# Expert layer's second batch: up weights loaded raw and split on the chip instead of read back split, and the gate's token sums moved later in TensorE's order

### What is the reference?

```python
def _moe_ref(x, w_in, w_out):
    h = x @ w_in                       # 512 -> 2048
    g = h * (1.0 / (1.0 + np.exp(-h)))
    return (g @ w_out).astype(np.float32)

def _moe2_ref(x, w_gate, w1, w2):      # 1536 tokens, 512, 8 experts of 1024
    logits = x @ w_gate
    logits = logits - logits.max()
    P = np.exp(logits)
    for _ in range(8):
        P /= P.sum(1, keepdims=True) + 1e-09
        P /= P.sum(0, keepdims=True) + 1e-09
        P *= N / E
    out = np.zeros((N, D), dtype=np.float32)
    for e in range(E):
        h = np.maximum(x @ w1[e], 0.0)
        out += P[:, e:e + 1] * (h @ w2[e])
    return out.astype(np.float32)

def reference(q, k, v, n_global, n_local, ...):
    attn_out = _attn_ref(q, k, v, n_global, n_local)   # 2 batches of 768 tokens, local and global keys
    x = attn_out.transpose(0, 2, 1, 3).reshape(B * S, H * D)
    x = _moe_ref(x, w_in, w_out)
    return _moe2_ref(x, w_gate, w1, w2)
```

### What does the change do?

The store of the split up weights and their reading back are taken out. From `FAST` on, each quad's raw weights are loaded, summed and split as in the steps before. The first three quads of `FAST` go through the ring of two raw buffers; all later ones through one further buffer, `fast_raw`, in the place of the third `fast_w` buffer, which moves. `next_fast_up(quad)` waits until the quad before has been split, then loads. In the steps from `FAST` on, the third quad's weights are split in the first quad's work, the fourth's in the third quad's, and the next step's first and second in the down product. In the step `GATE`, the matmuls that sum the gate's weights over tokens (`token_sums`) stand 9 to 12 matmuls later.

```diff
-        FAST_AT = (X_BYTES + 8 * PART, X_BYTES + 8 * PART + 2 * FT // 2 * 4 * 2 * P, G_END)
+        FAST_AT = [X_BYTES + 4 * PART + n * FT * 2 * P * 4 for n in range(3)]
         fast_w = [place(at, (f"fast_w{n}", [FT // 2, 2, 2 * P], F32R))[0][0] for n, at in enumerate(FAST_AT)]
+        (fast_raw,), _ = place(G_END, ("fast_raw", UP, F32))
...
+        RING_QUADS = FAST_QUAD + UP_BUFS
...
+        def raw_up(quad):
+            return up_raw[:, quad % RAWS, :, :, :] if quad < RING_QUADS else fast_raw[:]
...
                 def next_up(quad):
-                    sp.wait_ge(up_ready, len(PIECES) * (quad - RAWS + 1))
-                    if quad < FAST_QUAD:
+                    if quad < RING_QUADS:
+                        sp.wait_ge(up_ready, len(PIECES) * (quad - RAWS + 1))
                         load_up(quad)
-                    if quad - RAWS >= FIRST_KEPT:
-                        save_up(quad - RAWS)
+
+                def next_fast_up(quad):
+                    if quad < QUADS:
+                        sp.wait_ge(up_ready, len(PIECES) * quad)
+                        load_up(quad)
 
...
-                def load_fast_up(quad):
-                    if quad < QUADS:
-                        source = quad - FAST_QUAD + FIRST_KEPT
-                        sp.wait_ge(product, made[quad - UP_BUFS, "P4"])
-                        if quad - UP_BUFS < FAST_QUAD:
-                            sp.wait_ge(up_saved[quad % UP_BUFS], saved_up(quad - UP_BUFS))
-                        sp.wait_ge(up_saved[source % UP_BUFS], saved_up(source))
-                        sp.dma_start(up_hl[quad % UP_BUFS][:].rearrange("p c s k f -> p (c s k f)").bitcast(F32), up_kept[quad - FAST_QUAD]).then_inc(fast_up_in[quad % UP_BUFS], 16)
-
                 def load_fast_w(m):
                     e, k = divmod(m, 7)
                     if e < E:
                         if m < 3:
-                            sp.wait_ge(up_ready, len(PIECES) * FAST_QUAD)
+                            sp.wait_ge(xc_ready, SLOTS * len(turns))
+                            sp.wait_ge(up_ready, len(PIECES) * RING_QUADS)
                             sp.wait_ge(down_ready, FT * FAST)
                             sp.wait_ge(down_summed, 4 * PAIRS_KEPT)
-                            if m == 2:
-                                sp.wait_ge(dsum_ready, PAIRS_KEPT)
                         else:
                             sp.wait_ge(group_done, 2 * (m - 2))
...
                     if s == FAST - 1:
                         save_sums(s, 1)
-                        load_fast_up(FAST_QUAD)
                         next_down(tile + 6)
+                        next_up(quad + 6)
                         next_down(tile + 7)
                         save_pair(s, 2)
                         save_sums(s, 2)
-                        load_fast_up(FAST_QUAD + 1)
...
-                        load_fast_up(FAST_QUAD + 2)
+                        sp.wait_ge(dsum_saved, 16 * PAIRS_KEPT)
+                        next_fast_up(RING_QUADS)
                         for m in range(3):
                             load_fast_w(m)
...
                 for s in range(FAST, STEPS):
                     e, quad = s - FAST, s * FP
+                    if s > FAST:
+                        next_fast_up(quad + 3)
                     load_share(e + 1)
-                    for i in range(FP - 1):
-                        load_fast_up(quad + UP_BUFS + i)
+                    next_fast_up(quad + 4)
                     for k in range(7):
                         load_fast_w(7 * e + 3 + k)
-                        if k == 1:
-                            load_fast_up(quad + UP_BUFS + FP - 1)
+                        if k == 0:
+                            next_fast_up(quad + 5)
+                        elif k == 4:
+                            next_fast_up(quad + 6)
...
-                for n in range(QUADS - FAST_QUAD):
+                for s in range(FAST, STEPS):
+                    quad, n = s * FP, (s - FAST) * FP
                     mix_hidden(n)
+                    sum_up(quad + 3)
+                    for i in range(1, FP):
+                        mix_hidden(n + i)
+                    if s < STEPS - 1:
+                        for i in range(4, 7):
+                            sum_up(quad + i)
...
-                    if s < FAST:
-                        pe.wait_ge(up_ready, len(PIECES) * quad + PIECE_OF[w] + 1)
-                    else:
-                        pe.wait_ge(fast_up_in[quad % UP_BUFS], 16 * ((quad - FAST_QUAD) // UP_BUFS + 1))
+                    pe.wait_ge(up_ready, len(PIECES) * quad + PIECE_OF[w] + 1)
...
                             feed(j, t)
+                            if t == 2 and j - 1 in after_tile:
+                                after_tile[j - 1]()
                             if j == FT - 1 and t == len(banks) - 3:
                                 p1(s + 1, 0)
                             if j == FT - 1 and t == len(banks) - 2:
                                 p5(s + 1, 0)
-                        if j in after_tile:
-                            after_tile[j]()
...
                             if s == GATE and i == 1:
                                 turn_logits()
+                            if s == GATE and i == 3:
+                                token_sums(1)
                             if i > 0:
                                 p4(s * FP + i - 1)
                             if s == GATE and i == 2:
@@ -1121,8 +1118,8 @@
                                 turn_mix()
                             if s == GATE and i == 0:
                                 logits()
-                            elif s == GATE and i > 1:
-                                token_sums(i - 1)
+                            elif s == GATE and i == 3:
+                                token_sums(2)
...
@@ ScalarE
+                def fast_split(s, i, piece):
+                    if i == 0 and s > FAST:
+                        split_up(s * FP + 2, piece)
+                    elif i == 2:
+                        split_up(s * FP + 3, piece)
+
                 def fast_quad(s, i):
                     e = s - FAST
                     keep_p1(s, i)
                     if i > 0:
                         high(e, T1, i - 1)
                     keep_p5(s, i)
+                    fast_split(s, i, 0)
                     keep_u2(s, i)
                     high(e, O11, i)
+                    fast_split(s, i, 1)
                     keep_u3(s, i)
+                    fast_split(s, i, 2)
 
                 def fast_down(s):
                     e = s - FAST
                     high(e, T1, FP - 1)
                     for k in range(2, 7):
                         high(e, k, None)
+                        if k in (3, 6):
+                            for piece in range(len(PIECES)):
+                                split_up((s + 1) * FP + k // 3 - 1, piece)
...
```

More of the change, by code:

```diff
@@ L130, in mixture_kernel @@
         (totals,), _ = place(0, ("totals", [7, 2, HALF], F32))
-        (odd_share,), _ = place(X_BYTES + 4 * PART, ("odd_share", [2, HALF], F32))
+        (odd_share,), _ = place(X_BYTES - 2 * PART, ("odd_share", [2, HALF], F32))
         share = [even_share, odd_share]
@@ L135, in mixture_kernel @@
         (fast_l,), _ = place(G_AT, ("fast_l", [7, FT // 2, HALF], F32R))
-        FAST_AT = (X_BYTES + 8 * PART, X_BYTES + 8 * PART + 2 * FT // 2 * 4 * 2 * P, G_END)
+        FAST_AT = [X_BYTES + 4 * PART + n * FT * 2 * P * 4 for n in range(3)]
         fast_w = [place(at, (f"fast_w{n}", [FT // 2, 2, 2 * P], F32R))[0][0] for n, at in enumerate(FAST_AT)]
+        (fast_raw,), _ = place(G_END, ("fast_raw", UP, F32))
         (rows_out,), _ = place(EARLY_END - UP_BYTES, ("rows_out", [QB, DM], F32))
-        up_kept = nc.dram_tensor("up_kept", [E * FP, P, 2 * SLOTS * 2 * P], F32)
         down_kept = nc.dram_tensor("down_kept", [E, P, FT // 2, 2, 7 * 2 * P], F32)
@@ L230, in mixture_kernel @@
         stored = sem("stored")
-        up_saved = [sem(f"up_saved{i}") for i in range(UP_BUFS)]
         pair_saved = [sem(f"pair_saved{i}") for i in range(DOWN_BUFS // 2)]
@@ L240, in mixture_kernel @@
         mix_copied = sem("mix_copied")
-        fast_up_in = [sem(f"fast_up_in{i}") for i in range(UP_BUFS)]
         fast_w_in = [sem(f"fast_w_in{i}") for i in range(3)]
@@ L317, in mixture_kernel @@
         FAST_QUAD = FP * FAST
-        FIRST_KEPT = FP * GATE
+        RING_QUADS = FAST_QUAD + UP_BUFS
         FIRST_TILE = FT * GATE
@@ L358, in mix_of @@
             return t % WIDE * TB + t // WIDE
-        def saved_up(quad):
-            return 16 * ((quad - FIRST_KEPT) // UP_BUFS + 1)
         def pair_of(tile):
@@ L376, in acc @@
             return x_sb[:, 2 * (t // 3):2 * (t // 3) + 2, c * S + t % 3 * (DM // 2):c * S + (t % 3 + 1) * (DM // 2)]
+        def raw_up(quad):
+            return up_raw[:, quad % RAWS, :, :, :] if quad < RING_QUADS else fast_raw[:]
         def up_slot(quad, n):
```

(30 more changed lines are left out.)

### What does the profiler show before the change?

The page is one execution under the profiler, slowest core; times in us unless marked ns, Lnnn a source line. Parts: engine busy times, 40 slices in busy tenths (PEclk is TensorE's granted clock), DMA queues, the critical chain, the costliest instruction groups (busy, mean ns, idle before and its releaser), DMA issues.

```text
span 1370.8 us, 22616 instructions
## 1 busy us (share of the span) xinstructions
PE 1317.0 (96%) x8119; PEld 1246.1 (91%) x8119; DVE 879.6 (64%) x1506; ACT 578.5 (42%) x1155; POOL 497.1 (36%) x502
## 2 busy tenths in 40 slices
PE   9999999999999999989999999589999999999998
PEld 7899999999879898879989898589999999999998
DVE  8876687586787576656766576454655646464556
ACT  7974445263526353535445353232232414232232
POOL 6554030414273644444554522313241504233150
PEclk9999999999999999999999999889999999999999
DMA  9723121216496968777786967867777686778735
GB/s 330 237 80 108 47 77 47 79 46 242 173 328 234 367 259 333 286 278 274 302 318 262 355 238 246 290 241 252 261 224 248 205 273 234 267 265 238 265 105 170
DMA packets 138896, 311.31 MB, mean 227 GB/s; under 512 B 8000, under 2 KB 88224, under 8 KB 130592
## 3 DMA queue, kind: packets, MB, share of 16 engines
q1 hardware_dynamic: 138784, 309.82, 63.9%
HBM read 189.16 MB, written 120.64 MB: 226 GB/s over the span
## 4 chain that ended last, share of the span: by engine, by line
PE 77%; DMA 12%; DVE 4%; POOL 3%; SPq 2%; ACT 1%; issue 1%; ACTq 0%; POOLq 0%; DVEq 0%
PE bank L902 39%; PE bank L1011 13%; PE bank L971 10%; PE bank L968 10%; DMA fast_w<-down_kept 5%; DMA down_raw<-w_down 3%; DMA down_kept<-dsum_hl 2%; PE bank L818 2%; DVE up_hl L1710 2%; PE bank L801 2%; PE bank L785 1%; DMA up_hl<-up_kept 1%; DVE dsum_hl L1739 1%; SPq L511 1%; SPq L583 1%
## 5 line engine op out<-in xcount | busy, mean ns | idle before, releaser
L902 PE MATMUL bank<-xc_h,up_hl 128*128 128x384 f32 x2240 | 590.7, 337 | 30.1 <-DMA up_hl<-up_kept 18.5
L902 PEld LDWEIGHTS bank<-xc_h,up_hl 128*128 128x128 f32 x2240 | 408.5, 189 | 38.9 <-issue 20.2
L902 PE MATMUL bank<-xc_l,up_hl 128*128 128x384 f32 x1120 | 376.1, 336 | 0.0
L1011 PE MATMUL bank<-fast_h,fast_w 128*128 128x384 f32 x896 | 236.3, 339 | 8.1 <-DMA fast_w<-down_kept 8.1
L971 PE MATMUL bank<-down_hl,hid_h 128*128 128x512 f32 x768 | 238.0, 391 | 2.4 <-DVE down_hl L1715 2.3
L902 PEld LDWEIGHTS bank<-xc_l,up_hl 128*128 128x128 f32 x1120 | 211.5, 189 | 1.4
L1011 PEld LDWEIGHTS bank<-fast_h,fast_w 128*128 128x128 f32 x896 | 164.0, 189 | 10.4 <-DMA fast_w<-down_kept 10.4
L971 PEld LDWEIGHTS bank<-down_hl,hid_h 128*128 128x128 f32 x768 | 143.1, 188 | 31.6 <-DVE down_hl L1715 4.1
L1710 DVE TENSOR_TENSOR up_hl<-up_raw,up_hl 128x768 fp32r<-128x768 f32 x138 | 140.9, 1055 | 17.0 <-ACT up_hl L1231 15.1
L1011 PE MATMUL bank<-fast_l,fast_w 128*128 128x384 f32 x448 | 151.4, 338 | 0.0
L971 PE MATMUL bank<-down_hl,hid_l 128*128 128x512 f32 x384 | 149.9, 390 | 0.0
(11 more groups left out here) (160 smaller groups left out, 1777.4 us busy)
## 6 DMA issues: line engine op xcount, KB each, us to landing
up_kept<-up_hl SPq DMA_DIRECT2D x32, 1792.0 KB, 9.9
up_hl<-up_kept SPq DMA_DIRECT2D x32, 1792.0 KB, 8.7
fast_w<-down_kept SPq DMA_DIRECT2D x56, 1024.0 KB, 5.8
down_kept<-dsum_hl SPq DMA_DIRECT2D x32, 1024.0 KB, 6.1
up_raw<-w_up SPq DMA_DIRECT2D x48, 512.0 KB, 5.2
down_raw<-w_down SPq DMA_DIRECT2D x96, 256.0 KB, 3.2
down_kept<-down_hl SPq DMA_DIRECT2D x32, 512.0 KB, 5.6
v_sb<-vw SPq DMA_DIRECT2D x44, 256.0 KB, 4.5
```

Source lines behind the costliest of these rows:

```text
L902: mm = nc.tensor.matmul(ps[:, 0:HALF], a[quad % UP_BUFS][:, w, k, :], b[x][:, k, :], start=(n == 0 and not add), stop=(n == 5), skip_group ...
L1011: mm = nc.tensor.matmul(ps[:, 0:HALF], w[:, f, a, half * P:half * P + P], x[b], start=(f == 0 and a == b), stop=(f == FT // 2 - 1 and a == 1))
```

### How long did it take before?

| | before |
|---|---|
| median of 3 runs | 1368.22 us (1368.11 to 1374.45) |
| profiled execution, its own time | 1372.64 us |
| its span | 1370.8 us |
| TensorE busy | 1317.0 us (96%) |
| VectorE busy | 879.6 us (64%) |
| ScalarE busy | 578.5 us (42%) |
| GpSimd busy | 497.1 us (36%) |
| mean granted TensorE clock | 0.989 |
| memory read, written | 189.16 MB, 120.64 MB |

### Did it help?

Run time went up by 3.2%.

| | before | after |
|---|---|---|
| median | 1370.26 us (1368.11 to 1374.45) | 1413.77 us (1412.38 to 1416.25) |
| profiled span | 1370.8 us | 1412.4 us |
| TensorE busy | 1317.0 us | 1333.1 us |
| VectorE busy | 879.6 us | 987.1 us |
| ScalarE busy | 578.5 us | 635.6 us |

The ratio is 1.0316, with a 95% interval of 1.0283 to 1.0348: 43.5 us slower. Both kernels issue the same 8119 matmuls; after the change they take 16.1 us more busy time.

What follows compares the result with a forecast made beforehand. The prediction took TensorE to set the pace; its terms, -24 + 38 + 7 = +21 us, with a little off for sooner raw loads, gave 1386 us, range 1362 to 1398.

Steps and rivals of the forecast that it cites:

- Direction: Whole kernel: slower by over 0.5% at chance 0.72, within 0.5% at 0.10, faster by over 0.5% at 0.18.
- chain of waits: Second batch's eight expert steps: late T1, copy of P5, VectorE's second piece; 4.2 to 5.4 us a step, 38 in all.
- the first part: Each second-batch expert step: ScalarE casts late T1 before copying the third quad's P5, so TensorE waits 3.4 us.
- the second: Each second-batch expert step: VectorE's second piece follows three of its operations, so the fourth quad's P5 stands about 2 us more.
- the old hole: Second batch's first expert step: TensorE's 18.2 us wait for the fourth quad's split weights; most of it was to go.
- the gate's sums: TensorE's waits before the gate's weights are summed over tokens were to shrink from 4.6 to about 0.6 us.
- one step's cost: Added waits in one expert step of the second batch, put at 4.2 to 5.4 us.
- The down weights: In seven steps a down weight load behind the next quad's split ends about 2.2 us late: 7 us more.
- The load's latency: Second-batch steps, one raw buffer: the fourth quad's weights land 5.2 us after the third quad's split is done.
- The gain: Most of the first step's 18.2 us wait, 1.5 us of slow matmuls and shorter waits at the gate: 24 us together.
- The allowance for faster landings: Raw loads in the second batch may land sooner on emptier queues; a little was taken off the +21 us sum.

### Why was the prediction wrong in size?

**The main cause.** The change made the kernel 43.5 us slower (1370.3 to 1413.8 us) because in each expert step of the second batch GpSimd's sums and the splits of the up weights on ScalarE and VectorE stand, in program order, in front of work that TensorE needs at once. With everything of the change in place but these operations cut to 8 of 128 columns, the kernel took 1358.1 us, 55.7 us less than the change and 9.9 us less than before. The loss has two parts: TensorE's waits from 930 us to the end rose from 11.6 us (7.7 for down weights, 3.9 for a copy) to 48.4 us (22.4 for split pieces, 12.0 for down weights, 10.1 for a copy of P5, 3.9 as before), and the same matmuls took longer, 416.2 us before and 435.1 us after over the seven later steps, with the granted clock over 930 to 1350 us at 1.00 before and 0.97 after. That is 37 us of waits and 19 us of slower matmuls; the first step, 14.8 us shorter, takes part of it back.

**Direction and chain of waits: right, the parts partly by luck.** The prediction followed the order of one step: third quad split, fourth quad's raw load, GpSimd's four sums, then only the mixing of the second quad, ScalarE's cast, the copy of P5, and VectorE's second piece behind three of its own operations. It gave 3.4 us of wait for the copy of P5 and about 2 us for the fourth quad's weights, 4.2 to 5.4 us a step. In the step read from the trace these waits are 1.49 us for the copy and 1.31 and 1.85 us for the first two split pieces, 4.65 us together: the total fits because the first part was too large and the second too small. The link of the second piece is confirmed by what is left without the work: 0.9 us a step.

**The step that failed: the sum counted the new costs as waits only.** On the side of the gain it had 1.5 us for matmuls at a lower clock behind the old hole; on the side of the cost it had nothing, as if waits of 1 to 2 us left the clock alone. They did not. In the step read, the granted clock was 0.75 in the stretch of 4 us with the last of three waits and 0.83 in the next, and 36 matmuls took 8.09 us instead of 6.26; with the wait of 3.66 us for down weights it was 0.59, and 48 matmuls took 10.26 us instead of 8.35. Over all seven later steps the same matmuls took 19.0 us more, 2.7 us a step, beside 36.7 us more of idle time. With the sums and splits thinned, both went: matmuls of 1316.0 us in the whole execution against 1333.1 in the change and 1317.0 before. With the raw load of the fourth quad left out and the down weights first, two waits were left (3.2 us a step); in the step read they were followed by a clock of 0.50, and 36 matmuls took 9.35 us. That kernel still took 1391.4 us, and its matmuls 18.9 us more than before. The Trainium skill (TensorE: Matmul & The Clock Gate, "What's actually happening") lists 1.2 GHz as TensorE's idle state and 2.4 GHz as the busy one; the trace agrees, with 0.50 of full speed behind these waits. No run here holds the clock up with the waits in place, so the split into waits and clock is read from the trace, not isolated.

**The sum, stretch by stretch.** The prediction started from 1368.2 us and so forecast +18 us. In the profiled executions, up to the second batch it had -4 us (the gate's sums) and got +0.7. In the first step it had about -15 (the hole and its slow clock, less one step's cost) and got -14.8. In the seven later steps it had about +40 of waits (33 for the chain, 7 for down weights) and got +55.7: 36.7 of idle time, near the forecast, and the 19.0 of slower matmuls that it left out. It also took about 3 us off for faster landings. So the slower matmuls are the largest term that it missed, and the gate's sums the next.

**The down weights: about right.** The prediction said that the next step's raw load would block the sync queue until a split was done and make a down weight load 2.2 us late, 7 us more in all. The waits rose from 8.1 to 13.7 us, 5.6 us more. With that load put ahead in the queue the kernel took 1398.1 us, 15.6 us less: all 13.7 us of these waits went, the 8.1 us that stood before the change too, and about 2 us of slow matmuls.

**The load's latency: a small part.** The chain ran through one raw buffer, so the load's landing time was in it; but with the load left out and all work kept, the time fell only by 7.7 us, with executions from 1400.5 to 1413.9 us. With the down weights' load first as well, VectorE was 3.93 of 4 us busy where TensorE waited for it, so its work is the likely bound there. With the work thinned and the load in place, TensorE's waits from 930 us on were 12.3 us, against 11.6 before the change.

**The gain: one term right, one wrong.** The hole of 18.2 us at the first step did go, as forecast, though not for 20 us in the whole time. With only the load that caused it moved ahead of the output stores, the kernel before fell by 8.1 us with 6.6 us of the hole left, so it was real time. With the whole change in and the sums and splits thinned, the gain was 9.9 us; new waits of 2.5 us for down weights being split, 1.8 us for a down weight load and 0.9 us for a split piece had come in near the first step. The 4 us for moving the gate's sums over tokens were wrong: moved alone they gave 1369.15 against 1369.69 us, ratio 1.0005 (0.9985 to 1.0025). The wait for `mix` fell from 4.6 to 2.7 us and a new wait of 2.8 us for a split piece stood in the same stretch. A wait that goes is not time gained where the next one in the chain takes its place.

**The allowance for faster landings.** The prediction took about 3 us off, from 1389 to 1386, since raw loads on emptier queues might land sooner. They did, in 3.7 us instead of 5.2, and the wait for the copy of P5 came out shorter than forecast (1.49 instead of 3.4 us), but the waits for the split pieces came out longer.

**What is left open.** Whether another order of the same work (the mixing of the second quad ahead of the fourth's sums, or the pieces spread otherwise over VectorE's idle time) would hide it was not tried. Nor was a second raw buffer, and no run takes the added work from one engine alone.

### What carries over to other kernels?

An engine that is 57% busy, as VectorE was here from 930 to 1350 us before the change (68% after), may still have no free place where the work is put, as its queue runs in program order: the work delays whatever stands behind it, and what counts is how far each later operation can slip before the critical engine needs it. Follow one period of the steady state, operation by operation, and multiply by the number of periods; a one-time hole of 18 us is soon outweighed. And price clusters of short waits of TensorE above their length, where the trace shows the clock falling behind them: here 37 us of added idle time came with 19 us of slower matmuls, half as much again.

### What did the runs show of the hardware?

Waits of only 1.36 and 1.87 us, with 1.28 us of matmuls between them, were followed by 4 us at a granted clock of 0.50, in the kernel with the down weights first and the fourth raw load left out. Behind waits alike, 36 matmuls took 9.35 us in two of its steps and 7.95 to 8.09 us in the other five, so the same waits do not always cost the same. In the kernel with thinned work, waits of 0.9 and 0.6 us a step left the clock at 1.00 from 1000 to 1200 us.

GpSimd and VectorE stretch each other. VectorE's subtraction of 128x384 took 734 ns on average before the change and 935 ns after (930 to 1350 us), and 781 ns with the added work thinned. A sum of 128x256 took GpSimd 0.73 us alone, and 2.25 us where VectorE ran a subtraction of two on-chip operands for 2.11 us (the timelines of GpSimd and of VectorE after the change):

```profile
1098.85 2.25 POOL L648 TENSOR_TENSOR fast_raw<-fast_raw 128x256 f32<-128x256 f32 x1
1101.06 0.73 POOL L649 TENSOR_TENSOR fast_raw<-fast_raw 128x256 f32<-128x256 f32 x1
```

```profile
1098.39 2.11 DVE L1987 TENSOR_TENSOR fast_l<-hid_g,fast_h 128x1536 fp32r<-128x1536 f32 x1
```

The Trainium skill (SBUF — State Buffer, "SBUF: two separate sides") says that the two engines share one pair of ports, and that a VectorE operation with two inputs in SBUF, against a GpSimd operation that reads SBUF, holds it for the whole instruction while the other waits. The trace agrees: the sum ends 0.6 us after VectorE's operation does, a little less than its 0.73 us alone. So work added to both engines can cost more than its durations alone.
